# P of the tiles from the ninth on: turned by VectorE in squares of 32 and placed by DMA through DRAM, where TensorE transposed it

### Which function is being tuned?

```python
k_p = k.reshape(B, H, Sp, pool, D).mean(axis=3)
v_p = v.reshape(B, H, Sp, pool, D).mean(axis=3)
scores = scale * np.matmul(q, k_p.transpose(0, 1, 3, 2))
scores = scores - np.max(scores, axis=-1, keepdims=True)
attn = np.exp(scores)
attn = attn / (np.sum(attn, axis=-1, keepdims=True) + 1e-09)   # this is P: tokens x 72 keys, for each head
x = np.matmul(attn, v_p)                                        # -> 4608 tokens x 512
h = x @ w_in;   x = (h - np.tanh(h)) @ w_out                    # layer 1, d_ff = 2048
h = x @ w2_in;  g = where(h >= 1, h, where(h <= -1, 0, (h + 1)**2 / 4));  out = g @ w2_out   # layer 2
```

### What does the change do?

From tile 8 on (`TURNED = 8`), `transpose_p` and the two copies out of PSUM are gone. `turn_p` has VectorE transpose each square of 32 x 32 of P where it stands, for all heads at once (128 x 768, the third block of keys being 8 wide and padded), into two buffers of the ring; `save_p` writes the result to DRAM, 384 KB; `gather_p` reads it back in three transfers, one for each block of keys, so that the keys come to lie on the partitions of `y_buf`. The ring is narrowed from five buffers to three ahead of tile 8. The tiles' places in a block go from slots 3, 10, 17, 24 to slots 3, 9, 17, 23, `attend_pair` goes from five slots after an odd tile's place to seven, and the places of `load_q`, `pool_k`, `pool_v` and `transpose_k` are moved with it. The scores wait for `normalise` of the tile before rather than for the copies of its transposed P.

```diff
@@ -40,6 +40,7 @@
     LAG = 2
     RING = 6
     Q_BUF = RING - 1
+    TURNED = 8
 
     W_IN, W_OUT = (w1_in, w2_in), (w1_out, w2_out)
 
@@ -71,7 +72,8 @@
         v_pool = put("v_pool", HOLD, [SP, 2, H * D])
         kT = put("kT", HOLD + 4096, [P, 2, PAIRS, 2, SP])
         pT0 = put("pT", HOLD + 8704, [P, 2, NT])
-        prob0 = put("prob", HOLD + 12800, [P, H, SP])
+        prob_wide = put("prob", HOLD + 12800, [P, H * SP + 24])
+        prob0 = prob_wide[:, 0:H * SP].rearrange("p (h s) -> p h s", h=H)
         row_max, row_sum = (put(n, SMALL + i * 64, [P, 2, H]) for i, n in enumerate(("row_max", "row_sum")))
         ident = put("ident", SMALL + 128, [P, P])
         half = put("half", SMALL + 640, [P, 2])
@@ -84,7 +86,15 @@
         first_pT, first_prob = put("first_pT", G, [P, 2, NT]), put("first_prob", G + 4096, [P, H, SP])
         pT = [pT0[:, :, :], y_buf[:, 0:2, :], act_buf[:, :, :], first_pT[:, :, :]]
         pair_pT = y_flat.rearrange("p (h n) -> p h n", h=H)
-        prob = [prob0[:, :, :],
+
+
+        key_parts = [(at, min(BLK, SP - at)) for at in range(0, SP, BLK)]
+        p_wide = prob_wide[:, :]
+        prob_squares = bass.AP(p_wide.tensor, p_wide.offset, [list(p_wide.ap[0]), [BLK, len(key_parts)], [SP, H], [1, BLK]])
+        p_turned = ring[:, 3:5, :].rearrange("p r n -> p (r n)")[:, 0:len(key_parts) * H * BLK]
+        p_scratch = nc.dram_tensor("p_scratch", (P, len(key_parts) * H * BLK), f32, kind="Internal").ap()
+        squares = y_flat.rearrange("p (a h n) -> p h a n", h=H, n=BLK)
+        prob = [prob0,
                 y_flat[:, 2 * NT:2 * NT + H * SP].rearrange("p (h s) -> p h s", h=H),
                 third_prob[:, :, :],
                 first_prob[:, :, :]]
@@ -144,6 +154,8 @@
         s_pT_ps, s_pT = sem("s_pT_ps"), [sem("s_pT0"), sem("s_pT1")]
         s_pv = sem("s_pv")
         s_prob = sem("s_prob")
+        s_wide = sem("s_wide")
+        s_p_turned, p_saved, p_gathered = sem("s_p_turned"), sem("p_saved"), sem("p_gathered")
         s_kT_zero = sem("s_kT_zero")
         s_x_hi, s_x_lo = sem("s_x_hi"), sem("s_x_lo")
         s_h = sem("s_h")
@@ -189,11 +201,22 @@
         def second_half(n):
             return (s_pT_early, n) if n < TPB else (s_pT[1], n - TPB + 1)
 
+
+        def banks_left(n):
+            return [(s_prob, n)] if n > TURNED else [(s_pT[0], n), second_half(n)]
+
+
+        def p_ready(n):
+            return [(p_gathered, 16 * len(key_parts) * (n - TURNED))] if n > TURNED else [(s_pT[0], n), second_half(n)]
+
         def first_tile(b):
             return b * S // P
 
         def k_after(b):
             return TPB if b == 1 else first_tile(b)
+
+        def k_turned(t):
+            return max((b + 1 for b in range(2, B) if first_tile(b) <= t + 2), default=2)
 
         def token_parts(first, n):
             at, parts = first, []
@@ -214,7 +237,7 @@
 
         def base(t):
             n, j = divmod(t, TPB)
-            return (8, 14, 20, 25)[j] if n == 1 else 2 * FC * (n - 1) + 3 + 7 * j
+            return (8, 14, 20, 25)[j] if n == 1 else 2 * FC * (n - 1) + (3, 9, 17, 23)[j]
 
         at(8, "transpose_k", 1)
         for h, slot in enumerate((1, 3, 5, 6, 7), 3):
@@ -232,20 +255,26 @@
             else:
                 first = base(t - 1) + (t - 1 == TPB)
                 for piece in range(8):
-                    at(first + piece * (b0 - 2 - first) // 8, "load_q", t, piece)
+                    at(first + piece * (4 if t > TURNED else b0 - 2 - first) // 8, "load_q", t, piece)
                 at(b0 - 1, "shuffle_q", t)
             at(b0 + 1, "scores", t)
             at(b0 + 1, "exponentials", t)
             at(b0 + 2, "normalise", t)
-            at(b0 + 4, "transpose_p", t)
+            if t < TURNED:
+                at(b0 + 4, "transpose_p", t)
+            else:
+                at(b0 + 2, "turn_p", t)
+                at(b0 + 3, "save_p", t)
+                at(b0 + 4, "gather_p", t)
             if t % 2:
-                at(b0 + 5, "attend_pair", t - 1)
+                at(b0 + (7 if t >= TURNED else 5), "attend_pair", t - 1)
         for b in range(2, B):
             b0 = base(first_tile(b))
             for h in range(H):
-                at(b0 - 10 + h, "pool_k", b, h)
-                at(b0 - 4 + h, "pool_v", b, h)
-            at(b0, "transpose_k", b)
+                at(b0 - 13 + h, "pool_k", b, h)
+                at(b0 - 3 + h, "pool_v", b, h)
+            at(b0 - 3 + first_tile(b) % 2, "transpose_k", b)
+        at(base(TURNED) - 4, "narrow_ring", 3)
         W_AHEAD = 6
         for layer in range(2):
             for f in range(FC):
@@ -314,7 +343,7 @@
         then("split_w_out", 0, 0)
         then("split_w_in", 0, 3)
         then("warm", 10)
-        then("narrow_ring")
+        then("narrow_ring", Q_BUF)
         for slot in range(2 * STEPS + 1):
             for stage, args in side.get(slot, []):
                 then(stage, *args)
@@ -381,7 +410,8 @@
                 layer, f = args
                 settle(stage, args, (s_wo_lo, layer * FC + f + 1), spare=f % 2 - RING if layer else 2 * H + TPB + f if f < 3 else None)
             elif stage == "narrow_ring":
-                size, turn = Q_BUF, turn % Q_BUF
+                size, turn = args[0], turn % args[0]
+                left = tenant[size:Q_BUF]
             elif stage == "load_q":
                 landed[Q_BUF] += 32
                 q_landed[args[0]] = landed[Q_BUF]
@@ -572,7 +602,23 @@
                 e.dma_start(slot_of(i).bitcast(f32).rearrange("p i c m -> p (i c m)"), w2_sums[i % PROD2, :, :]).then_inc(
                     w_in_slot[i % WSLOTS], 16)
 
+            def save_p(t):
+                e.wait_ge(s_p_turned, t - TURNED + 1)
+                e.dma_start(p_scratch[:, :], p_turned).then_inc(p_saved, 16)
+
+            def gather_p(t):
+                e.wait_ge(p_saved, 16 * (t - TURNED + 1))
+                if t % 2 == 0:
+                    e.wait_ge(s_pv, t)
+                    for m in range(4):
+                        e.wait_ge(stored[m], 16 * (t // TPB - 1))
+                for part, (key, n) in enumerate(key_parts):
+                    dst = y_flat[key:key + n, t % 2 * TPB * H * BLK:(t % 2 + 1) * TPB * H * BLK]
+                    src = p_scratch[:, part * H * BLK:(part + 1) * H * BLK].rearrange("(a p) m -> p a m", a=TPB)[0:n, :, :]
+                    e.dma_start(dst.rearrange("p (a m) -> p a m", a=TPB), src).then_inc(p_gathered, 16)
+
             part = {"pool_k": pool_k, "pool_v": pool_v, "transpose_q": transpose_q, "load_q": load_q, "split_w_in": split_w_in,
+                    "save_p": save_p, "gather_p": gather_p,
                     "split_w_out": split_w_out, "load_w_raw": load_w_raw,
                     "load_x_raw": load_x_raw}
             for stage, args in sync_order:
@@ -616,9 +662,10 @@
                 bank = a_ps[0][:, 1, :]
                 e.wait_ge(*k_pooled(b, H - 1 if b else H - 2))
                 if b > 0:
-                    e.wait_ge(*second_half(k_after(b)))
-                    if b > 1 and k_after(b) % 2 == 0:
-                        e.wait_ge(s_x_lo, k_after(b))
+                    for done in banks_left(k_after(b)):
+                        e.wait_ge(*done)
+                    if b > 1:
+                        e.wait_ge(s_x_lo, k_after(b) // 2 * 2 - 2 + k_after(b) % 2 * 2)
                 for m in range(PAIRS):
                     n = P if b or m < PAIRS - 1 else D
                     i = e.transpose(bank[0:n, m * SP:(m + 1) * SP], k_pool[b][:, m * P:m * P + n], ident[0:SP, 0:SP])
@@ -659,8 +706,8 @@
                 if t == TPB - 1:
                     e.wait_ge(s_v_copied, 1)
                 if t > TPB and t % 2:
-                    e.wait_ge(s_pT[0], t)
-                    e.wait_ge(*second_half(t))
+                    for done in banks_left(t):
+                        e.wait_ge(*done)
                 elif before(t):
                     e.wait_ge(s_x_lo, before(t))
                 e.wait_ge(s_kT, 2 * (tile_halves(t)[-1][0] + 1))
@@ -696,17 +743,20 @@
                 i.then_inc(s_pv, 1)
 
             def attend_pair(t):
-                e.wait_ge(s_pT[0], t + 2)
-                e.wait_ge(*second_half(t + 2))
+                for done in p_ready(t + 2):
+                    e.wait_ge(*done)
+                e.wait_ge(s_kT, 2 * k_turned(t))
                 parts = token_parts(t * P, 2 * P)
                 e.wait_ge(s_vp, v_ready[parts[-1][0]])
                 for m in range(PAIRS):
                     for b, row, _, n in parts:
                         for par in range(2):
                             at, h = (m % 2) * 2 * P + row, 2 * m + par
+                            src = pair_pT[0:SP, h, row:row + n]
+                            if t >= TURNED:
+                                src = squares[0:SP, h, row // BLK:(row + n) // BLK, :]
                             i = e.matmul(a_banks[par * D:(par + 1) * D, m // 2, at:at + n],
```

(20 more changed lines are left out.)

### Where does the old version spend its time?

How to read it: one execution, slowest core, us unless ns; L and a number is a source line. 1 busy time by engine, 2 the same in 40 slices (tenths; PEclk the granted TensorE clock), 3 DMA queues, 4 the chain that set the end, 5 groups by cost and what they waited for, 6 DMA issues and landing times.

```text
span 1673.7 us, 22741 instructions
## 1 busy us (share of the span) xinstructions
PE 1663.2 (99%) x8378; PEld 1423.9 (85%) x8378; DVE 872.8 (52%) x1414; ACT 666.2 (40%) x1234; POOL 244.3 (15%) x373
## 2 busy tenths in 40 slices
PE   8999999999999999999999999999999999999999
PEld 7788888888888888888888889888988988989988
DVE  8656454364454554644354666546446446446443
ACT  4442222222222222222234666545545545545544
POOL 3513012021120020200033652000000000000000
PEclk9999999999999999999999999999999999999999
DMA  9323012021121121210213744644634534634531
GB/s 213 103 73 90 17 53 51 7 76 32 40 61 39 23 54 38 65 32 13 64 63 94 244 143 149 190 119 120 194 114 120 195 114 120 195 116 122 155 116 63
DMA packets 166766, 163.00 MB, mean 97 GB/s; under 512 B 86080, under 2 KB 102464, under 8 KB 166656
## 3 DMA queue, kind: packets, MB, share of 16 engines
q1 hardware_dynamic: 161136, 143.46, 30.5%
q0 software_dynamic: 5520, 18.09, 2.9%
HBM read 127.93 MB, written 33.55 MB: 96 GB/s over the span
## 4 chain that ended last, share of the span: by engine, by line
PE 96%; SPq 2%; DMA 0%; ACT 0%; DVE 0%; issue 0%; POOL 0%; ACTq 0%
PE y_banks L744 8%; PE h_banks L725 8%; PE y_banks L746 8%; PE y_banks L745 8%; PE h_banks L726 8%; PE h_banks L730 8%; PE h_banks L778 7%; PE h_banks L779 7%; PE h_banks L781 7%; PE y_banks L806 5%; PE y_banks L804 5%; PE y_banks L808 5%; PE a_banks L804 3%; PE a_banks L806 3%; PE a_banks L808 3%; PE a_banks L670 2%
## 5 line engine op out<-in xcount | busy, mean ns | idle before, releaser
L948 DVE TENSOR_TENSOR act_buf<-h_banks,act_buf 128x512 f32<-128x512 f32 x144 | 99.5, 691 | 358.2 <-ACT act_buf L1181 358.2
L1181 ACT ACTIVATE act_buf<-h_banks 128x512 f32<-128x512 f32 x144 | 86.0, 598 | 456.0 <-PE h_banks L730 456.0
L744 PE MATMUL y_banks<-g_hi,wo_hi 128*128 128x512 f32 x576 | 229.4, 398 | 0.0
L725 PE MATMUL h_banks<-x_hi,wi_hi 128*128 128x512 f32 x576 | 228.7, 397 | 0.0
L778 PE MATMUL h_banks<-c_hi,w_ring 128*128 128x384 f32 x672 | 225.8, 336 | 0.0
L726 PE MATMUL h_banks<-x_hi,wi_lo 128*128 128x512 f32 x576 | 225.4, 391 | 0.0
L779 PE MATMUL h_banks<-c_hi,w_ring 128*128 128x384 f32 x672 | 225.2, 335 | 0.0
L746 PE MATMUL y_banks<-g_hi,wo_lo 128*128 128x512 f32 x576 | 224.8, 390 | 0.0
L745 PE MATMUL y_banks<-g_lo,wo_hi 128*128 128x512 f32 x576 | 224.6, 390 | 0.0
L781 PE MATMUL h_banks<-c_lo,w_ring 128*128 128x384 f32 x672 | 170.5, 334 | 0.0
L730 PE MATMUL h_banks<-x_lo,wi_hi 128*128 128x512 f32 x576 | 154.9, 391 | 0.0
(11 more groups left out here) (181 smaller groups left out, 2653.2 us busy)
## 6 DMA issues: line engine op xcount, KB each, us to landing
w_ring<-w_sums SPq DMA_DIRECT2D x280, 256.0 KB, 2.6
w_sums<-w_ring SPq DMA_DIRECT2D x56, 256.0 KB, 2.0
x_raw<-x_scratch SPq DMA_DIRECT2D x6, 1536.0 KB, 8.1
x_scratch<-y_buf POOLq DMA_DIRECT2D x32, 256.0 KB, 2.7
ring<-in_q SPq DMA_DIRECT2D x496, 16.0 KB, 1.8
ring<-in_moe_w_out SPq DMA_DIRECT2D x29, 256.0 KB
ring<-in_k SPq DMA_DIRECT2D x48, 144.0 KB
ring<-in_v SPq DMA_DIRECT2D x48, 144.0 KB
```

The source lines that it names most:

```text
L725: e.matmul(bank, wi_hi[:, f, c, :], x_hi[:, n % 2, c, :], start=c == 0, stop=False)
L744: e.matmul(y_ps[m], wo_hi[:, f, part], hi, start=first, stop=False)
```

### How long did it take before?

| | |
|---|---|
| median of 3 runs | 1672.38 us (1672.04 to 1673.06) |
| the profiled execution, its own time | 1675.53 us |
| span of its trace | 1673.7 us |
| TensorE matmuls busy | 1663.2 us, 99% |
| VectorE busy | 872.8 us, 52% |
| ScalarE busy | 666.2 us, 40% |
| GpSimd busy | 244.3 us, 15% |
| chain that ended last, on TensorE | 96% |
| matmuls of `transpose_p` (L679) | 288: 24 for tiles 0 to 2, 264 for tiles 3 to 35 |

### What happened to the run time?

Run time went down by 1.5%.

The changed kernel takes 1648.76 us (median; 1648.0 to 1650.2), beside 1672.72 us for the kernel before on the same chip. The ratio is 0.985, with a 95% interval from 0.9837 to 0.9864: 23 to 27 us less. The profiled execution took 1648.0 us.

What follows compares the result with a forecast made beforehand. The prediction took TensorE, busy 99% of the span, to bound the kernel where the change acts. It summed 1672.4 - 25.8 for removed transposes + 2.5 for waits = 1649 us, likely between 1644 and 1662.

Steps and rivals of the forecast that it cites:

- Bound by TensorE, so that a matmul taken away shortens the end: Where the change acts, TensorE is 99% busy; removing a matmul saves its distance between starts unless P makes TensorE wait.
- The price of the transposes: On TensorE, eight transposes take 0.79 us and slow the matmuls behind by 0.13: 0.92 a tile, 25.8 us for 28 tiles.
- The product with V costs nothing more for reading P in squares: On TensorE, the product with V keeps its matmuls, and its operand in squares adds no time.
- The way of P: From start of scores through VectorE's turn, store to DRAM and gather, P is in place after about 15.1 us.
- the waking: An allowance of 0.3 us within P's way, added to the turn, store and gather.
- a margin of 2 us: P in place about 15.1 us after the scores began, its product 17.2 us after them, leaving 2 us.
- 2.5 us for waits of the product: TensorE waits 2.5 us in all, at odd tiles where VectorE pools K or narrowed-ring loads share the queue.
- The way to the other side: DRAM round trip takes 11 us, not 6; TensorE waits 3 us before 14 pair products, 42 us, giving 1689; slower 0.09.
- its one large term: The 25.8 us taken from TensorE by removing the transposes of the 28 tiles from the ninth on.

### Why was the prediction right, and which of its terms were off?

The main cause of the measured outcome, stated outright: the kernel was bound by TensorE without gaps, and the change took eight transposes a tile, 0.91 us of TensorE's time, out of it for 28 tiles, while the longer way of P stayed hidden. With the transposes alone put back on TensorE, their results unread and all else as changed, the kernel took 1672.85 us, the time of before (ratio 1.000, 0.999 to 1.0009); with the round trip through VectorE and DRAM left out instead (and so P of these tiles out of the result), it took 1649.9 us, the time of after within the scatter, and between the first matmuls of blocks 1 and 8 it was 0.53 us shorter.

- **Bound by TensorE, so that a matmul taken away shortens the end.** Right. TensorE was 99% busy before and after, and the stretch that holds the tiles from the ninth on, between the first matmuls of blocks 1 and 8, shrank by 25.2 us.
- **The price of the transposes: 0.79 us for the eight and 0.13 for slower starts behind them, 25.8 us in all.** Right in size: putting them back cost 25.6 us. Read by the matmuls' durations it would have been wrong: eight times 272 ns are 2.2 us a tile, 61 us in all. Neighbours overlap in the pipeline (they start 99 ns apart), and only the distance of starts counts.
- **The product with V costs nothing more for reading P in squares.** Right: the matmuls of a pair take 1.89 us in the mean, from the first one's start to the start of what follows, in both traces.
- **The way of P: 7.8 us to the end of P, 1.0 to turn it, 2.8 for the store, 3.2 for the gather, 15.1 in all with the waking; the product at 17.2, so a margin of 2 us.** Near the middle of what was found. P stood at 7.8 us and the turn took 0.98. The store took 2.3 to 3.2 us and the gather 3.2 to 5.2. The waking, put at 0.3 us with no row behind it, was 0.02 to 0.04 us at a hand-over where nothing stood between. A turned tile that nothing held up was there after 14.4 us; of the 14 odd tiles, on which the product waits, the middle one was there after 15.8 and the worst after 17.9. So the range of arrivals was wider than one figure could say, and the product, at 17.45 us or a little later, stood just behind nearly all of it. With the product one slot earlier the kernel took 1668.68 us.
- **2.5 us for waits of the product.** Off: it measured 0.5 us, one wait in 14 pairs. The cause that was named, VectorE pooling K and the loads of the narrow ring, is the right one, but the pooling works in another way than was thought. The turn itself was not late: VectorE pools K behind it, and in every tile the turn ended 8.8 to 9.2 us after the scores began. It was the store that came late, by 1.3 us in six tiles (16, 17, 20, 21, 25, 29), since SyncE stood at a load that waited for a ring buffer. And the gather was long mostly where a load had been issued less than 0.8 us ahead of it: 3.9 to 4.6 us in four of five odd tiles behind a load of K of 144 KB (tiles 9, 13, 25, 27; tile 29 took 3.3), 5.2 behind one of weights of 256 KB (tile 31). Tile 25, the one that waited, had both the late store and the long gather. That the load made the gather long was read from this order and not tried.
- **The way to the other side, 3 us of waiting at each pair and 1689 us.** It did not come: from the end of the turn P took 5.6 us to its place when nothing held it up and 9.1 at the worst (tile 25), not 11. Its price was also short by a term. With the product one slot earlier, 12.6 us of waiting cost 20.9 us, as TensorE fell to half clock behind three waits. By that, 3 us at each pair would likely have cost more than the 42 us of waiting; how much more was not tried.

The sum came out at 1649 us against 1648.76 since its one large term was right. The term for waits was 2 us too large. With the measured terms the sum is 1672.7 - 25.6 + 0.5 = 1647.6 us, 1.1 us under the median; the times scatter by 2 us, from 1648.0 to 1650.2, and what the 1.1 us are stays open. So the agreement to a quarter of a microsecond is chance.

The Trainium skill ("VectorE: DVE Perf Modes", The three transpose paths and Rules for kernel authors) has TensorE as the path for a full transpose whose result may go to PSUM, and VectorE for squares of 32 only. In this case's traces TensorE takes 0.79 us for the eight transposes, VectorE 0.98 us for its squares, and DMA another 5.6 us or more to place them. Against that rule the slower path gave the faster kernel here, 1648.76 us beside 1672.72, because the quick one stood on the engine that set the end.

### What carries over to other kernels?

Where one engine is full without gaps, price what is to be taken from it by the distance between starts, and move it to any slower path whose latest arrival, not its typical one, still lies before its use. Read that arrival tile by tile: here the best of the odd tiles had 3.1 us to spare, the middle one 1.7 and the worst none, and one slot less of distance cost 20 us. When such a path is late, look at what stands ahead of its DMA in the queue's order, not only at the engine that makes the data.

### What did the runs show of the hardware that was not expected?

- A wait on TensorE can cost more than it lasts. With the product one slot earlier, waits of 1.57, 2.34 and 2.17 us were followed by 6.8, 3.4 and 6.8 us at a granted clock of one half (1.2 GHz in place of 2.4), with TensorE fully busy in that time, while others of 1.45 and 1.65 us in the same run were not. In the kernel before, 2.25 us of idleness at 48 us was followed by 3.4 us at half clock; in the kernel after, 1.63 us at the same place was not. So the length of one wait alone did not settle it. The Trainium skill ("TensorE: Matmul & The Clock Gate", Part 1) has the throttled state as the default, which activity lifts; the traces agree so far that the clock fell only behind idle time of TensorE. The profiled executions of the kernel before and after reached block 1 2.4 us apart, with the same work of TensorE ahead of it, for the most part by the longer wait and the half clock behind it.
- A store of 384 KB into DRAM and the gather of its 288 KB in pieces of 1 KB beside it took 5.6 us together from the end of the turn (8.81 to 14.43 us after the scores began), the gather issued only when the store had landed.
- 11 MB more written to HBM and 8 MB more read (33.55 to 44.56 and 127.93 to 136.18 MB, by the pages of before and after), and 27 us more of stream transposes on VectorE, moved TensorE by nothing but the one wait of 0.53 us.
